# Sliding-window attention in half tiles of 64 queries, normalised after P.V

**Profile.** How to read it: one execution, slowest core, us unless ns; L and a number is a source line. 1 busy time by engine, 2 the same in 40 slices (tenths; PEclk the granted TensorE clock), 3 DMA queues, 4 the chain that set the end, 5 groups by cost and what they waited for, 6 DMA issues and landing times.

```text
span 807.0 us, 10840 instructions
## 1 busy us (share of the span) xinstructions
PE 748.0 (93%) x3884; PEld 613.9 (76%) x3884; DVE 354.2 (44%) x901; ACT 304.6 (38%) x613; POOL 110.3 (14%) x90
## 2 busy tenths in 40 slices
PE   3649999899999999999999899999999999999992
PEld 1426666688878888788879789888888889898981
DVE  5898897253222252223564146434334342525200
ACT  2338998252222232223353044433433243425210
POOL 3560000000000004000230401110202020201111
PEclk9859999999999999999998999999999999999996
DMA  7904430970000002000625426364545537282222
GB/s 242 347 20 131 140 108 3 338 245 0 1 1 1 0 1 107 0 0 0 249 92 209 146 69 206 96 189 124 140 162 109 207 45 269 37 278 26 27 27 28
DMA packets 40272, 89.19 MB, mean 111 GB/s; under 512 B 6816, under 2 KB 6816, under 8 KB 40224
## 3 DMA queue, kind: packets, MB, share of 16 engines
q1 hardware_dynamic: 33696, 73.73, 26.0%
q0 software_dynamic: 6528, 14.83, 9.8%
HBM read 62.80 MB, written 25.75 MB: 110 GB/s over the span
## 4 chain that ended last, share of the span: by engine, by line
PE 87%; DVE 5%; issue 2%; ACT 2%; DMA 1%; DVEq 0%; POOL 0%; SPq 0%; ACTq 0%; POOLq 0%
PE ps L1415 21%; PE ps L1400 20%; PE ps L1327 17%; PE ps L1317 16%; PE ps L1202 3%; PE ps L1216 3%; PE ps L1240 2%; DVE s_probs L829 2%; PE ps L1388 2%; PE ps L1344 1%; DVE s_probs L797 1%; PE ps L1338 1%; PE ps L1236 1%; DMA out<-y_sb,meta_tok 1%; DVE s_inv L817 1%
## 5 line engine op out<-in xcount | busy, mean ns | idle before, releaser
L1415 PE MATMUL ps<-w_hi,hT_hi 128*128 128x512 f32 x256 | 103.0, 402 | 0.0
L1415 PE MATMUL ps<-w_hi,hT_lo 128*128 128x512 f32 x256 | 100.5, 392 | 0.0
L1415 PE MATMUL ps<-w_lo,hT_hi 128*128 128x512 f32 x256 | 100.3, 392 | 0.0
L1054 DVE TENSOR_TENSOR w_lo<-w_raw,w_hi 128x2048 fp32r<-128x2048 f32 x36 | 82.6, 2294 | 37.0 <-ACT w_hi L648 37.0
L1105 DVE SCALAR_TENSOR_TENSOR hT_lo<-ps,hT_hi 128x448 fp32r<-128x448 f32 (+2 forms) x64 | 39.8, 624 | 122.5 <-ACT hT_hi L686 122.3
L515 POOL DMA_INDIRECT out<-y_sb,meta_tok x32 | 50.5, 1579 | 286.6 <-DVE meta_w L1097 139.1
L938 DVE SCALAR_TENSOR_TENSOR g_sb<-ps,g_sb 128x512 f32<-128x512 f32 x48 | 33.2, 692 | 121.1 <-ACT g_sb L614 120.0
L614 ACT ACTIVATE g_sb<-ps 128x512 f32<-128x512 f32 x48 | 28.7, 598 | 142.6 <-PE ps L1317 142.6
L686 ACT ACTIVATE hT_hi<-ps 128x448 fp32r<-128x448 f32 (+2 forms) x64 | 34.8, 544 | 125.7 <-PE ps L1400 125.7
L504 POOL DMA_INDIRECT expert_rows<-x_rows,slots_i x24 | 26.9, 1120 | 376.2 <-DVE slots_i L1044 369.8
L1327 PE MATMUL ps<-w_hi,gT_hi 128*128 128x512 f32 x192 | 76.5, 398 | 0.4 <-DVE gT_lo L940 0.3
(11 more groups left out here) (161 smaller groups left out, 1188.9 us busy)
## 6 DMA issues: line engine op xcount, KB each, us to landing
w_raw<-w SPq DMA_DIRECT2D x32, 1024.0 KB, 8.8
xg<-expert_rows SPq DMA_DIRECT2D x32, 262.0 KB, 11.3
expert_rows<-pad_rows SPq DMA_DIRECT2D x24, 262.0 KB, 4.8
k_sb<-kT_near SPq DMA_DIRECT2D x8, 704.0 KB, 5.3
w_raw<-w_in SPq DMA_DIRECT2D x4, 1024.0 KB, 7.5
w_raw<-w_out SPq DMA_DIRECT2D x4, 1024.0 KB, 12.7
out<-pad_rows SPq DMA_DIRECT2D x13, 256.0 KB, 9.4
q_sb<-qT SPq DMA_DIRECT2D x8, 384.0 KB, 3.6
```

The costliest lines, as they stand in the source:

```text
L1054: dve.tensor_tensor(piece(w_lo, s, i), piece(w_raw, s, i), piece(w_hi, s, i).bitcast(F32), ALU.subtract).then_inc(ready, 1)
L1415: m = pe.matmul(ps[:, Y_BANKS[t % 2], :], a[:, f, rows_of(t)], w[:, slot, l2_cols(f)], start=(f == 0 and k == 0), stop=(f == HALF_F - 1 an ...
```

**Timings so far.**

- median of 3 runs: 805.6 us (804.61 to 806.65)
- profiled execution: 808.84 us, span 807.0 us, mean granted clock 0.967
- TensorE busy: 748.0 us (93%), 3884 matmul records
- VectorE busy: 354.2 us (44%)
- ScalarE busy: 304.6 us (38%)
- GpSimd busy: 110.3 us (14%)
- HBM read, written: 62.80 MB, 25.75 MB

**Computes.**

```python
# q, k, v: (2, 8, 768, 64) float32; n_sink = 4, window = 128
scores = (1.0 / np.sqrt(64)) * np.matmul(q, k.transpose(0, 1, 3, 2))
is_sink = pos[None, :] < n_sink
rel = pos[:, None] - pos[None, :]
keep = is_sink | ((rel >= 0) & (rel < window))
scores = np.where(keep, scores, -1e9)
a = np.exp(scores - scores.max(-1, keepdims=True))
a = a / (a.sum(-1, keepdims=True) + 1e-9)
attn = np.matmul(a, v)                # then (B, S, H*D) = (1536, 512)
h = np.maximum(attn @ w_in, 0.0)      # (1536, 2048)
x2 = (h * h) @ w_out
# then: noisy top-2 router over 8 experts, out[tok] += weight * (relu(x2 @ w1[e]) @ w2[e])
```

**Change tried.** Attention runs in 24 batches of two query tiles and two heads (four units). Each query tile is two halves of 64 queries, stacked on the partitions of PSUM, and each half sees its own 192 near keys and 16 sink columns, 208 in all, so that K begins with 128 columns of zeros and ends with the sinks, and V is loaded in overlapping runs of 128 keys and in tails of 64 keys and 16 sinks. The mask keeps the negated scaled score and its minimum, which is the bias of the exponential, so the negation goes. The sum gets its epsilon by an addition of two tensors. The probabilities are not divided: P.V makes queries on the partitions and 64 head columns, VectorE multiplies that by the inverse sums, and two further transposes per batch turn the output. The transposed main part (128 keys) is copied by ScalarE, the tail by VectorE. Q and K loads wait for scores, V loads for P.V. Loops over batches are unrolled, GpSimd makes the mask's index tables with more instructions, its tables for the general case only there, and the stores of zeros to the output follow the attention. Some of the declarations and of GpSimd's part are left out here.

```diff
-SINKS = 32
-SHORT_COLS = 2 * P + SINKS
-KEY_COLS = 2 * P + (QT - 2) * SHORT_COLS
-LOADS = 5
-TURN = 2 * QT
-AHEAD = 3
+SINKS = 16
+HQ = P // 2
+WIN = P + HQ
+COLS = WIN + SINKS
+TAIL = COLS - P
+K_COLS = P + SEQ + SINKS
+V_TILES = SEQ // HQ + 1
 STAGES = PAIRS * QT
+PB = QT // 2
+BATCHES = PAIRS * PB
+BUFS = 3
...
+        def batch_out(t, n):
+            c, at = n // PB % DC, n // PB // DC * SEQ + n % PB * 2 * P
+            return t[:, c, at:at + 2 * P]
+        MAIN, REST, PV, TURNED = 4, 5, 6, 7
+        def four(bank, rows):
+            return ps[0:rows, bank, :].rearrange("p (u s) -> p u s", u=4)
...
-            def load_pair(pair, slot):
-                sp.dma_start(q_sb[:, slot, :], qT[:, pair, :]).then_inc(qkv_in[slot], 16)
-                sp.dma_start(k_sb[:, slot, :], kT_near[:, pair, :]).then_inc(qkv_in[slot], 16)
-                sp.dma_start(v_sb[:, slot, :], v[:, pair, :]).then_inc(qkv_in[slot], 16)
-                load_sinks(pair, slot)
-            def load_sinks(pair, slot):
-                for hh in range(2):
-                    a = v[0:SINKS, bass.ds(pair, 1), hh * QT * DH:hh * QT * DH + DH].rearrange("p a d -> p (a d)")
-                    sp.dma_start(sinks_v[hh * SINKS:(hh + 1) * SINKS, slot, hh * DH:(hh + 1) * DH], a)\
-                      .then_inc(qkv_in[slot], 16)
-            sp.wait_ge(sinks_zeroed, 1)
-            load_pair(0, 0)
-            load_pair(1, 1)
+            def load_qk(pair, slot):
+                sp.dma_start(q_sb[:, slot, :], qT[:, pair, :]).then_inc(qk_in[slot], 16)
+                sp.dma_start(k_sb[:, slot, :], kT[:, pair, :]).then_inc(qk_in[slot], 16)
+            def load_v(pair, slot):
+                sp.dma_start(v_sb[:, slot, :, :, :].rearrange("p t h d -> p (t h d)"), v[:, pair, :]).then_inc(v_in[slot], 16)
+                sp.dma_start(vt_sb[0:TAIL, slot, :, :, :].rearrange("p t h d -> p (t h d)"), v_tail[:, pair, :])\
+                  .then_inc(v_in[slot], 16)
+            for pair in range(2):
+                load_qk(pair, pair)
+                load_v(pair, pair)
...
+            sp.wait_ge(short_ready, 1)
+            short = sp.value_load(is_short[:, :], min_val=0, max_val=1)
+            with sp.If(short == 1):
+                for pair in range(2, PAIRS):
+                    sp.wait_ge(s_scores, PB * (pair - 1))
+                    load_qk(pair, pair % 2)
+                    sp.wait_ge(s_pv, PB * (pair - 1))
+                    load_v(pair, pair % 2)
...
+            sp.wait_ge(attn_done, 1)
+            for i in range(4):
+                sp.dma_start(piece(w_raw, 1, i), mlp_source(1, i)).then_inc(w_piece[i], 16)
...
+            def s_soften(n):
+                buf = n % BUFS
+                for u in range(4):
+                    a = s_probs[:, buf, u, :]
+                    act.wait_ge(s_masked, 4 * n + u + 1)
+                    act.activation(a, a, ACT.Exp, bias=s_min[:, buf, u:u + 1], scale=-1.0,
+                                   accum_out=s_sum[:, buf, u:u + 1]).then_inc(s_exp, 1)
+            def s_copy_main(n):
+                act.wait_ge(s_T, n + 1)
+                act.activation(s_probsT[:, n % 2, 0::2, :], four(MAIN, P), ACT.Copy).then_inc(s_T_main, 1)
+            def s_high(n):
+                act.wait_ge(s_oT, n + 1)
+                act.activation(batch_out(xT_hi, n), ps[:, TURNED, 0:2 * P], ACT.Copy).then_inc(x_hi_done, 1)
...
+                s_soften(0)
+                s_soften(1)
+                s_copy_main(0)
+                for n in range(BATCHES):
+                    if n + 2 < BATCHES:
+                        s_soften(n + 2)
+                    if n + 1 < BATCHES:
+                        s_copy_main(n + 1)
+                    if n >= 1:
+                        s_high(n - 1)
+                s_high(BATCHES - 1)
...
+            then(dve.memset(eps[:, :], 1e-9))
...
+            dve.wait_ge(near_done, 2)
+            then(dve.tensor_scalar(near[:, :, :], rel_t[:, :, :], window_f, MASKED, ALU.is_ge, ALU.mult))
+            then(dve.tensor_scalar(sink[:, :, :], key_t[:, :, :], n_sink_f, MASKED, ALU.is_ge, ALU.mult))
+            then(dve.tensor_tensor(bias[:, 0, :], sink[:, 0, :], near[:, 0, :], ALU.max))
+            then(dve.tensor_tensor(bias[:, 1:3, :], sink[:, 1:3, :], near[:, 1:2, :].to_broadcast([P, 2, COLS]), ALU.max))
+            def s_mask(n):
+                buf = n % BUFS
+                if n >= BUFS:
+                    dve.wait_ge(s_T, n - BUFS + 1)
+                dve.wait_ge(s_scores, n + 1)
+                for u in range(4):
+                    st, hh = u // 2, u % 2
+                    qt = n % PB * 2 + st
+                    dve.tensor_tensor_reduce(s_probs[:, buf, u, :], ps[:, 2 * (n % 2) + hh, st * COLS:(st + 1) * COLS],
+                                             bias[:, min(qt, 2), :], -SCALE, 3.0e38, ALU.add, ALU.min,
+                                             s_min[:, buf, u:u + 1]).then_inc(s_masked, 1)
+            def s_copy_tail(n):
+                dve.wait_ge(s_T, n + 1)
+                dve.tensor_copy(s_probsT[0:TAIL, n % 2, 1::2, :], four(REST, TAIL)).then_inc(s_T_tail, 1)
+            def s_invert(n):
+                buf = n % BUFS
+                dve.wait_ge(s_exp, 4 * n + 4)
+                dve.tensor_tensor(s_inv[:, buf, :], s_sum[:, buf, :], eps[:, :], ALU.add).then_inc(s_added, 1)
+                dve.wait_ge(s_added, n + 1)
+                dve.reciprocal(s_inv[:, buf, :], s_inv[:, buf, :]).then_inc(s_inverted, 1)
+            def s_norm(n):
+                dve.wait_ge(s_inverted, n + 1)
+                dve.wait_ge(s_pv, n + 1)
+                dve.tensor_tensor(o_sb[:, n % 2, :, :], ps[:, PV, 0:2 * P].rearrange("p (u d) -> p u d", u=4),
+                                  s_inv[:, n % BUFS, :].unsqueeze(2).to_broadcast([P, 4, DH]), ALU.mult).then_inc(s_normed, 1)
+            def s_low(n):
+                dve.wait_ge(x_hi_done, n + 1)
+                dve.tensor_tensor(batch_out(xT_lo, n), ps[:, TURNED, 0:2 * P], batch_out(xT_hi, n).bitcast(F32),
+                                  ALU.subtract).then_inc(x_lo_done, 1)
...
+                s_mask(0)
+                s_mask(1)
+                s_copy_tail(0)
+                s_invert(0)
+                for n in range(BATCHES):
+                    if n + 2 < BATCHES:
+                        s_mask(n + 2)
+                    if n + 1 < BATCHES:
+                        s_copy_tail(n + 1)
+                        s_invert(n + 1)
+                    s_norm(n)
+                    if n >= 1:
+                        s_low(n - 1)
+                s_low(BATCHES - 1)
+                dve.wait_ge(x_lo_done, BATCHES)
+                dve.sem_inc(attn_done, 1)
...
+            def s_score(n):
+                slot = n // PB % 2
+                if n % PB == 0:
+                    pe.wait_ge(qk_in[slot], 32 * (n // PB // 2 + 1))
+                if n >= 2:
+                    pe.wait_ge(s_masked, 4 * (n - 1))
+                for st in range(2):
+                    for at, size, k_at in ((0, WIN, None), (WIN, SINKS, P + SEQ)):
+                        for hh in range(2):
+                            a = slice(hh * DH, (hh + 1) * DH)
+                            for h in range(2):
+                                t = 2 * (n % PB * 2 + st) + h
+                                k0 = t * HQ if k_at is None else k_at
+                                m = pe.matmul(ps[h * HQ:(h + 1) * HQ, 2 * (n % 2) + hh, st * COLS + at:st * COLS + at + size],
+                                              q_sb[a, slot, t * HQ:(t + 1) * HQ], k_sb[a, slot, k0:k0 + size], start=True, stop=True)
+                m.then_inc(s_scores, 1)
...
+            def s_transpose(n):
+                buf = n % BUFS
+                if n >= 1:
+                    pe.wait_ge(s_T_main, n)
+                    pe.wait_ge(s_T_tail, n)
+                for u in range(4):
+                    pe.wait_ge(s_exp, 4 * n + u + 1)
+                    pe.transpose(four(MAIN, P)[:, u, :], s_probs[:, buf, u, 0:P], ident[:, :])
+                    t = pe.transpose(four(REST, TAIL)[:, u, :], s_probs[:, buf, u, P:COLS], ident[:, :])
                 t.then_inc(s_T, 1)
...
+            def s_output(n):
+                slot = n // PB % 2
+                if n % PB == 0:
+                    pe.wait_ge(v_in[slot], 32 * (n // PB // 2 + 1))
+                pe.wait_ge(s_T_main, n + 1)
+                pe.wait_ge(s_T_tail, n + 1)
+                if n >= 1:
+                    pe.wait_ge(s_normed, n)
+                for u in range(4):
+                    st, hh = u // 2, u % 2
+                    for chunk, (rows, v_t) in enumerate(((P, v_sb), (TAIL, vt_sb))):
+                        for h in range(2):
+                            t = 2 * (n % PB * 2 + st) + h
+                            m = pe.matmul(ps[h * HQ:(h + 1) * HQ, PV, u * DH:(u + 1) * DH],
```

(199 more changed lines are left out.)

129 lines of the change are left out of this document (31 added, 98 removed).

**After the run.** The kernel now needs 2.8% less time.

The changed kernel takes 783.3 us (median, 780.99 to 784.95) against 806.1 us for the kernel before (804.61 to 807.49): the ratio is 0.9715, 95% interval 0.9693 to 0.9738, or 22.8 us less. Both medians are of four runs; the forecast, 791 us with 776 to 808, starts from the 805.6 us of the first three.

The account below looks back on a forecast made before the run. The prediction took TensorE as the attention's limit, apart from a stretch where GpSimd's splits delay VectorE. Sum: 805.6 - 22 (stretch) + 12 (TensorE) - 4 (start) = 791 us, range 776 to 808.

Parts of the forecast that it names:

- Attention before the MLP, and a gain in it moves the end one for one: Attention, about 12 to 141 us: the layers behind start when it ends, so time saved there shortens the whole equally.
- the slow stretch from 30 to 60 us: Attention: VectorE's normalisation takes 4.88 us, nearly coinciding with GpSimd's 4.56 us weight split; the stretch costs some 20 us.
- The change gives back most of it: Attention, 30 to 60 us: removing normalisation, negation and one-tensor addition returns most of 20 us; the sum takes 22.
- reads PSUM or two tensors: VectorE's remaining attention work: said to read these inputs, like the masking, which took its usual 0.44 us inside a split.
- TensorE needs 4.4 us for a batch against 3.9: TensorE in attention: a batch has 74 records, two stages 38 each; over 24 batches 12 us more.
- the long records: TensorE's 16 score records of 192 columns per batch: 1.1 us if the column halves overlap, 1.8 if not.
- the short ones: TensorE's 16 short score records for the sinks per batch: 0.6 us.
- the strongest way to the other side: TensorE in attention: many short records cost about 90 ns or more each, a batch 5.6 us, end 812 us; slower: 0.16.
- VectorE and ScalarE need about 3 us a batch: Attention: each of these two engines needs about 3 us per batch and stays behind TensorE.
- The start comes 4 us earlier: Start of the kernel: a shorter stretch at half clock, counted as 4 us less in the sum.
- not the limit: Attention loads: they grow from 1.5 to some 2.2 MB a pair, in 13 us, and were said not to bound it.

**Why the total was nearly right and two of its terms were not.**

The main cause of the 22.8 us is twofold, and the runs put a number on each half. First, less of VectorE's work waits for GpSimd's weight splits. With the splits moved behind the attention in both kernels, the kernel before took 812.4 us and the changed one 801.4 us, of which 24 us are added time (GpSimd needs 25.8 us for them, and 2 us pass in any case between attention and MLP); so the collision cost 18.0 us before and 5.6 us after, 12 us less. Second, the work of the attention itself got shorter on TensorE: with the splits out of the way the kernels are still 11 us apart, 10.3 us of it from the last 18 batches, and in the undisturbed part two stages took 4.09 us before, with TensorE busy 97% of the time, and a batch takes 3.48 us now. By the timelines the scores went from 1.13 to 1.00 us, the transposes of the probabilities from 1.25 to 1.02, and P.V with all that turns its output from 1.70 to 1.45.

Point by point:

- Attention before the MLP, and a gain in it moves the end one for one: right. The MLP starts 22.2 us earlier and the timed difference is 22.8 us.
- The cause of the slow stretch from 30 to 60 us is VectorE waiting for GpSimd: right, and its size nearly. The forecast said some 20 us, the late splits show 18.0 us.
- The change gives back most of it: mis-sized. The sum took 22 us for it, more than the 20 us that the forecast itself gave the whole stretch; it gave back 12 us. The step that failed is the sentence that what VectorE keeps "reads PSUM or two tensors" and so runs beside a split like the masking. The masking has one input in PSUM; the new addition of epsilon has both in SBUF, and it took 3.8 us in two of the batches instead of 0.15. With that one instruction turned into a reduction with a single input the kernel took 777.4 us, 5.9 us less than the change, and the reduction took 0.15 us in the middle of a split. So "two tensors" was no shield: two tensors in SBUF wait. Nor is one tensor in SBUF always free: the old addition and the old normalisation, both `tensor_scalar` on one SBUF tensor, took 3.71 and 4.88 us beside a split, and the reduction over one SBUF tensor did not wait. The Trainium skill has a rule for it in "SBUF — State Buffer", section "Who interferes with whom": a VectorE instruction with two SBUF inputs contends with a GpSimd instruction that reads SBUF, one with at most one SBUF input outside the two-port modes does not. The traces agree: 3.86 us for the addition of two SBUF tensors, 0.15 for the reduction, 0.44 for the masking with PSUM. No run reads the mode in which an instruction ran, so why the `tensor_scalar` forms waited is not shown.
- TensorE needs 4.4 us for a batch against 3.9, which costs 12 us: wrong in sign. A batch takes 3.48 us, and two stages really took 4.09 in the loop as a whole, for not every stage is as short as the one that the forecast took its 1.93 us from. Of the terms, the scores were put at 1.7 us with the sink records and took 1.00; the 32 P.V records were put at 1.4 us and took 1.08; the transposes were right. The 32 score records go by at 31 ns each. With the two half tiles' scores issued one after the other instead of alternately, the same records took 1.46 us and the kernel 789.5 us. So neighbours in different halves of the array's rows and of its columns get through faster than neighbours in different row halves alone, by 0.46 us in 32 records; that they run side by side is the reading of it, which the forecast had counted for the long records only (1.1 us) while it charged the short ones 0.6 us by themselves. The Trainium skill's "TensorEngine Tiling (Array Packing)", section "Available Configurations", lists four tiles of 64x64; the 1.00 us against 1.46 us is this case's sign that they can be used at once.
- "Many short records cost about 90 ns each and the end comes at 812 us", the strongest way to the other side: did not happen. A batch of 74 records in 3.48 us is 47 ns a record. Its price was off as well: by the forecast's own terms a batch of 5.6 us adds 24 x 1.7 = 41 us, and the end would come at some 820 us.
- VectorE and ScalarE need about 3 us a batch: right, 2.8 and 2.7 us.
- The start comes 4 us earlier, by a shorter stretch at half clock: about right. TensorE's first record comes 3.7 us earlier, the first batch's low part 3.2 us ahead of the second stage's, and the records go at their slow pace until 16.4 us instead of 26.3.
- Loads are "not the limit": wrong, and no term stood for it. The growth of a pair's loads to 2.2 MB was judged over a pair's average time. But the 4 MB of MLP weights are issued ahead of the third pair's K, which was issued at 25.2 us and landed at 37.4, and TensorE idled 8.3 us, falling to a clock of 0.69 in that window. Before, the slow VectorE left the loads more time than they needed; with the splits moved away that kernel too waits for a load, 4.4 us. With the weights issued behind the third pair the kernel took 782.4 us: the wait then fell on the fourth pair, 6.2 us long, and the splits, 9 us later, held up more of VectorE's additions. What the kernel would gain without this wait is not measured.

The errors pulled against one another. Forecast: -22 for the collision and +8 for the rest (+12 for TensorE, -4 for the start), -14 or 791 us. Measured: -12 for the collision and -11 for the rest. That is 10 us too much for the one and 19 us too little for the other; the 8 us left over fell inside the range by luck, not because the terms were good. The rest contains TensorE's gain, the earlier start, and the waits for loads of either kernel against one another, with transfers that the change also reorders: the stores of zeros, which were issued ahead of the third pair's loads until 28.4 us, now follow the attention. No run separates these. The traces without the collision put 10.3 us on the last 18 batches, where TensorE is busy nearly all the time, and 1.4 us on all the others together. With the collision TensorE sets the pace only from about 66 us on: from the eighth batch to the end the changed kernel is 9.2 us faster than the kernel before from its sixteenth stage.

That last limit was seen in a run as well. The slower score order cost 0.46 us in a batch, which would be 11 us over 24; the kernel got 4 to 6 us slower, and up to the eighth batch it had lost nothing.

**What to carry to other kernels.**

Before summing a per-step cost over all steps, mark the stretch in which something else sets the pace; here TensorE set the pace in the last 16 or so of 24 batches, and only there did its work count. Where GpSimd works beside VectorE, go through VectorE's instructions one by one, the tiny ones too, and look at form and inputs: two tensors in SBUF waited here, and so did `tensor_scalar` on SBUF, while a reduction over SBUF and everything that read PSUM did not. Four additions per partition held a whole pipeline for 3.8 us, twice. And when a slow stretch is relieved, look at what used to arrive in time only because of it.

**What was not expected of the hardware.**

- Float32 matmuls of 64x64 weights over 192 and 16 columns pass at 31 ns a record on average when neighbours alternate between the four quarters of the array (32 records in 1.00 us), and at 46 ns when they alternate between two (1.46 us).
- An addition over 128x4 elements with both inputs in SBUF took 3.86 us beside GpSimd's 4.51 us subtraction, a reduction over 128x8 with one input 0.15 us beside the same. An addition of a constant to 128x2 elements, one input, took 3.71 us.
- During TensorE's 8.3 us of idleness the granted clock fell: it is 0.69 over the window from 30 us and 0.50 from 34 to 43 us, the 1.2 GHz level, and 32 score records then took 1.91 us against 1.00. At the start the column does not show this: it reads 1.00 from 10 to 16 us, where 32 score records took 1.91 us as well. There the time of a known group of records tells more than the column.
